# Attention rounds of a fused kernel on TensorE: where the 64x64 products sit in the array, and when they are issued

**Profiler page.** One profiled execution on the slowest core, in us unless ns is written; L12 is line 12 of the kernel. 1 busy time (PEld: TensorE's weight loads), 2 busy tenths in 40 slices (PEclk: granted clock), 3 DMA queues, 4 the chain that ended last, 5 costly groups with the idle time before them and its releaser, 6 DMA issues.

```text
span 1678.8 us, 29062 instructions
## 1 busy us (share of the span) xinstructions
PE 1630.9 (97%) x11028; PEld 1586.9 (95%) x11028; DVE 1105.7 (66%) x1607; ACT 805.1 (48%) x1301; POOL 439.3 (26%) x582
## 2 busy tenths in 40 slices
PE   6999999999999999999999999999999999999999
PEld 6999988999989999999999999999999999999999
DVE  5444556576586659456744858669579578688585
ACT  2222333354444445344433556466475475575563
POOL 7877766203460454145134000000000000000000
PEclk9999999999999999999999999999999999999999
DMA  7799899889998998998899887787777787778675
GB/s 193 243 297 322 265 331 337 286 291 326 340 325 298 330 344 309 318 322 320 293 350 330 294 302 286 243 303 284 249 300 278 238 311 267 266 300 277 236 290 171
DMA packets 153386, 489.50 MB, mean 292 GB/s; under 512 B 18080, under 2 KB 68768, under 8 KB 124192
## 3 DMA queue, kind: packets, MB, share of 16 engines
q1 hardware_dynamic: 134368, 457.76, 78.3%
q10 hardware_dynamic: 18880, 29.89, 5.7%
HBM read 406.32 MB, written 81.26 MB: 290 GB/s over the span
## 4 chain that ended last, share of the span: by engine, by line
PE 66%; DMA 11%; POOL 8%; issue 5%; DVE 3%; SPq 1%; ACT 1%; POOLq 0%; DVEq 0%; ACTq 0%
PE banks L806 12%; PE banks L808 11%; PE banks L807 11%; PE banks L828 10%; PE banks L830 10%; PE banks L829 10%; POOL raw L598 3%; POOL prep_early L607 2%; DMA ring<-w_in_split 2%; DMA out_dram<-y 2%; DMA w_in_split<-prep_b 2%; DMA w_in_split<-prep_a 2%; POOL prep_early L605 2%; DMA raw<-pieces_dram 1%; DVE split_lo L1535 1%
## 5 line engine op out<-in xcount | busy, mean ns | idle before, releaser
L806 PE MATMUL banks<-combo_hi,ring 128*128 128x384 f32 x1512 | 519.1, 343 | 18.0 <-DMA ring<-w_in_split 8.6
L808 PE MATMUL banks<-combo_hi,ring 128*128 128x384 f32 x1512 | 507.8, 336 | 0.0
L807 PE MATMUL banks<-combo_lo,ring 128*128 128x384 f32 x1512 | 507.3, 336 | 0.0
L828 PE MATMUL banks<-split_hi,ring 128*128 128x384 f32 x1092 | 366.2, 335 | 6.8 <-DVE split_lo L1535 4.9
L830 PE MATMUL banks<-split_hi,ring 128*128 128x384 f32 x1092 | 364.9, 334 | 0.0
L829 PE MATMUL banks<-split_lo,ring 128*128 128x384 f32 x1092 | 364.9, 334 | 0.0
L806 PEld LDWEIGHTS banks<-combo_hi,ring 128*128 128x128 f32 x1512 | 285.2, 189 | 28.0 <-DMA ring<-w_in_split 11.9
L807 PEld LDWEIGHTS banks<-combo_lo,ring 128*128 128x128 f32 x1512 | 285.4, 189 | 0.0
L808 PEld LDWEIGHTS banks<-combo_hi,ring 128*128 128x128 f32 x1512 | 285.2, 189 | 0.0
L1068 ACT ACTIVATE chain<-banks 128x384 f32<-128x384 f32 x324 | 156.6, 488 | 226.9 <-PE banks L808 221.5
L1535 DVE TENSOR_TENSOR split_lo<-g,split_hi 128x768 fp32r<-128x768 f32 x234 | 231.4, 993 | 35.7 <-ACT split_hi L1145 33.9
(11 more groups left out here) (121 smaller groups left out, 2110.1 us busy)
## 6 DMA issues: line engine op xcount, KB each, us to landing
ring<-w_out_split SPq DMA_DIRECT2D x119, 1024.0 KB, 6.6
ring<-w_in_split SPq DMA_DIRECT2D x108, 1024.0 KB, 6.8
ring<-w_in_split SPq DMA_DIRECT2D x108, 768.0 KB, 7.1
ring<-w_out_split SPq DMA_DIRECT2D x35, 512.0 KB, 5.6
raw<-pieces_dram SPq DMA_DIRECT2D x136, 128.0 KB, 5.1
tile_in<-q_k_dram ACTq DMA_DIRECT2D x44, 384.0 KB, 6.2
w_in_split<-weights SPq DMA_DIRECT2D x36, 256.0 KB, 3.7
w_in_split<-prep_early SPq DMA_DIRECT2D x36, 256.0 KB, 3.5
```

Of the source, the lines that this page charges most:

```text
L806: pe.matmul(ps, w_lo, hi, start=first and k == 0, stop=False, skip_group_check=more)
L807: pe.matmul(ps, w_hi, lo, start=False, stop=False, skip_group_check=more)
L808: last = pe.matmul(ps, w_hi, hi, start=False, stop=k == 1, skip_group_check=more)
L828: pe.matmul(ps[:, j, :], w_lo, hi, start=first and k == 0, stop=False, skip_group_check=more)
```

**Timings so far.**

| | us |
|---|---|
| median of 3 runs | 1690.16 |
| lowest, highest | 1686.97, 1693.98 |
| the profiled execution, its own time | 1680.63 |
| its span | 1678.8 |
| TensorE busy in the span | 1630.9 (97%) |
| VectorE, ScalarE, GpSimd busy | 1105.7, 805.1, 439.3 |

**Task.**

```
scores = q_c @ k_c.T / 8                  # per batch, head and chunk: 64 x 64
attn   = exp(scores - rowmax);  attn /= rowsum + 1e-9
x      = attn @ v_c                       # tokens x 512
h      = sigmoid(x @ w_gate) * (x @ w_val);  x = h @ w_out           # 512 -> 1536 -> 512
h      = x @ w_in; g = 0 below -1, h above 1, else (h + 1)^2 / 4;  y = g @ w_out2   # 512 -> 2048 -> 512
```

**Patch.** Three things are changed together, from round 4 on.

1. In `scores` and `mix` the array's row half is now the chunk's parity and its column half the head, in both. `mix` thereby uses all four quarters in turn. The host lays q, k and v out to fit; a round's results are then plain 384-column rows, so `x_raw`, `x2_scratch` and the output need no interleaved halves, `save_x` and `make_x_hi` are one ACT instruction instead of two, `make_x_lo` is one DVE instruction instead of two, and a first-stage tile is stored by one DMA instead of two.
2. `scores(a)` stands directly in front of `mix(a - 1)` in TensorE's order, both in the passes and in the first stage. Scores use columns 0 to 191 of banks 0 and 1, mixes 192 to 383. In the passes the transposes go to bank 3. `shift` now waits for the mix before it (`mixed_done`) and for its copy (`x_saved`) ahead of its first read.
3. DVE's and ACT's orders in the passes are changed to fit: `shift` ahead of `gated1` and `add11`, `normalize` ahead of `gated21` and `tile_sums`, `exponentiate` ahead of `tanh1`.

```diff
-        def mix_ps(h):
-            return banks[h * CH:(h + 1) * CH, h, 0:N]
+        scores_ps, mix_ps = banks[:, 0:2, 0:N // 2], banks[:, 0:2, N // 2:N]
...
+        def round_tr(a):
+            return bank(0) if a < 2 * NR + 8 else bank(3)
...
             def scores(a):
                 pe.wait_ge(qk_loaded[a % 2], DMA * ((a - NR) // 2 + 1))
-                if a <= 2 * NR:
-                    pe.wait_ge(x_lo_ready, x_parts(a - 1))
-                else:
-                    pe.wait_ge(x_saved, 2 * (a - 2 * NR))
+                if a == NR:
+                    pe.wait_ge(x_lo_ready, NR)
+                elif a < 2 * NR + 8:
+                    pe.wait_ge(probs_t_copied, a)
...
-                    for h in range(2):
-                        for c in range(2):
-                            rows, at = slice(h * CH, (h + 1) * CH), (2 * b + c) * CH
-                            last = pe.matmul(scores_ps[c * CH:(c + 1) * CH, h, b * CH:(b + 1) * CH],
+                    for c in range(2):
+                        for h in range(2):
+                            rows, at = slice(c * CH, (c + 1) * CH), (2 * b + h) * CH
+                            last = pe.matmul(scores_ps[h * CH:(h + 1) * CH, c, b * CH:(b + 1) * CH],
...
             def transpose_probs(a):
+                if a > 2 * NR + 8 and a % 8 == 0:
+                    pe.wait_ge(y12_ready, (a - 2 * NR) // 8 - 1)
...
             def mix(a):
-                for c in range(GROUP):
-                    for h in range(2):
-                        rows, cols = slice(h * CH, (h + 1) * CH), slice(c * CH, (c + 1) * CH)
-                        last = pe.matmul(mix_ps(h)[:, cols], v_in[rows, cols], probs[rows, cols], start=True, stop=True)
+                for b in range(GROUP // 2):
+                    for c in range(2):
+                        for h in range(2):
+                            rows, at = slice(c * CH, (c + 1) * CH), (2 * b + h) * CH
+                            last = pe.matmul(mix_ps[h * CH:(h + 1) * CH, c, b * CH:(b + 1) * CH],
+                                             v_in[rows, at:at + CH], probs[rows, at:at + CH], start=True, stop=True)
...
-                        if third % 5 == 4 and third // 5 < 12:
-                            scores(NR + third // 5)
                         if third % 5 == 2 and 0 < third // 5 <= 12:
                             transpose_probs(NR + third // 5 - 1)
+                        if third % 5 == 3 and third // 5 < 12:
+                            scores(NR + third // 5)
                         if third % 5 == 3 and 0 < third // 5 <= 12:
                             mix(NR + third // 5 - 1)
...
+                    if attends and u <= 8:
+                        scores(round_of(p + 1, u - 1))
                     if attends and 2 <= u <= 9:
                         mix(round_of(p + 1, u - 2))
                     unit(p, u, one)
                     unit(p, u, two)
-                    if attends and u <= 8:
-                        scores(round_of(p + 1, u - 1))
...
             def save_x(a):
-                for h in range(2):
-                    into = x_raw[h * CH:(h + 1) * CH, r // 2:4:2, r % 2, hf * (N // 2):(hf + 1) * (N // 2)]
-                    act.activation(into.rearrange("p h (c s) -> p h c s", s=HALF), by_chunk(mix_ps(h)), ACT.Copy)\
-                       .then_inc(x_saved, 1)
+                into = x_raw[:, 2 * hf + r // 2, r % 2, :]
+                act.activation(into.rearrange("p (c n) -> p c n", c=2), mix_ps, ACT.Copy).then_inc(x_saved, 1)
...
             def shift(a):
+                dve.wait_ge(mixed_done, a)
+                if a > 2 * NR:
+                    dve.wait_ge(x_saved, a - 2 * NR)
                 dve.reduce_max(by_rows, scored, axis=AX_X).then_inc(max_done, 1)
...
+                    if attends and 1 <= u <= 8:
+                        shift(round_of(p + 1, u - 1))
                     if u and u % 2 == 0:
                         gated1(p, u // 2 - 1)
-                    if u in (5, 9):
-                        tile_sums(p, (u - 5) // 4)
                     add11(p, u)
-                    if attends and 1 <= u <= 8:
-                        shift(round_of(p + 1, u - 1))
-                    if u and u % 2 == 0:
-                        gated21(p, u // 2 - 1)
                     if attends and 1 <= u <= 8:
                         normalize(round_of(p + 1, u - 1))
+                    if u and u % 2 == 0:
+                        gated21(p, u // 2 - 1)
+                    if u in (5, 9):
+                        tile_sums(p, (u - 5) // 4)
```

More of the change, by code:

```diff
@@ L13 @@
 CH = 64
-HALF = 32
 GROUP = 6
@@ L491, in load_x2 @@
                 if k == 0:
-                    sp.wait_ge(x2_tile_stored, 2 * DMA * TILES)
+                    sp.wait_ge(x2_tile_stored, DMA * TILES)
                 else:
@@ L841, in output @@
                 elif p + 1 < MLP1:
[L842 removed]
+                    pe.wait_ge(x_saved, round_of(p + 1, 8) - 2 * NR)
                 else:
[L844 removed]
+                    pe.wait_ge(x_saved, round_of(p, 8) - 2 * NR)
                 out_pair(p, 1, 0)
@@ L976, in copy_probs_t @@
                 act.wait_ge(probs_t_done, a + 1)
-                act.activation(way.probs, way.tr if a < NR else bank(0), ACT.Copy).then_inc(probs_t_copied, 1)
+                act.activation(way.probs, way.tr if a < NR else round_tr(a), ACT.Copy).then_inc(probs_t_copied, 1)
             def make_first_x_hi(a, way):
@@ L987, in make_x_hi @@
                 act.wait_ge(mixed_done, a + 1)
-                for h in range(2):
-                    act.activation(x_hi(1, a - NR)[h * CH:(h + 1) * CH, :], mix_ps(h), ACT.Copy).then_inc(x_hi_ready, 1)
+                act.activation(x_hi(1, a - NR).rearrange("p (c n) -> p c n", c=2), mix_ps, ACT.Copy).then_inc(x_hi_ready, 1)
                 load_v(a + 1)
@@ L1027, in save_x2 @@
                 if t:
-                    act.wait_ge(x2_tile_stored, 2 * DMA * t)
+                    act.wait_ge(x2_tile_stored, DMA * t)
                 for j in (1, 3):
                     act.wait_ge(out_bank_done, t * KT + j + 1)
-                    act.activation(by_half(x2_tile[:, j, :]), by_chunk(out_ps[j]), ACT.Copy, scale=0.5).then_inc(x2_saved_act, 1)
+                    act.activation(x2_tile[:, j, :], out_ps[j], ACT.Copy, scale=0.5).then_inc(x2_saved_act, 1)
             def store_x2(t):
@@ L1035, in store_x2 @@
                 act.wait_ge(x2_saved_dve, 2 * (t + 1))
[L1036 to L1039, removed]
+                act.dma_start(x2[:, t, :, 0:N], x2_tile[:, :, :]).then_inc(x2_tile_stored, DMA)
             def combo_part(p, k):
@@ L1128, in split_part @@
                 if at == 0:
-                    act.wait_ge(x2_tile_stored, 2 * DMA * TILES)
+                    act.wait_ge(x2_tile_stored, DMA * TILES)
                 if at == 2:
@@ L1239, in _ @@
                         copy_chain(p, u, 1)
+                    if attends and 1 <= u <= 8:
+                        exponentiate(round_of(p + 1, u - 1))
                     if u % 2:
                         tanh1(p, u - 1)
-                    if attends and 1 <= u <= 8:
-                        exponentiate(round_of(p + 1, u - 1))
                     if u % 2:
@@ L1361, in make_x_lo @@
             def make_x_lo(a):
-                dve.wait_ge(x_hi_ready, x_parts(a))
-                for h in range(2):
-                    rows = slice(h * CH, (h + 1) * CH)
-                    dve.tensor_tensor(x_lo(1, a - NR)[rows, :], mix_ps(h), x_hi(1, a - NR)[rows, :].bitcast(F32),
-                                      op=ALU.subtract).then_inc(x_lo_ready, 1)
+                dve.wait_ge(x_hi_ready, a + 1)
+                lo, hi = (x(1, a - NR).rearrange("p (c n) -> p c n", c=2) for x in (x_lo, x_hi))
+                dve.tensor_tensor(lo, mix_ps, hi.bitcast(F32), op=ALU.subtract).then_inc(x_lo_ready, 1)
             def gated(m):
@@ L1388, in save_x2 @@
                 if t:
-                    dve.wait_ge(x2_tile_stored, 2 * DMA * t)
+                    dve.wait_ge(x2_tile_stored, DMA * t)
                 for j in (0, 2):
                     dve.wait_ge(out_bank_done, t * KT + j + 1)
-                    dve.tensor_scalar(by_half(x2_tile[:, j, :]), by_chunk(out_ps[j]), 0.5, None, ALU.mult).then_inc(x2_saved_dve, 1)
+                    dve.tensor_scalar(x2_tile[:, j, :], out_ps[j], 0.5, None, ALU.mult).then_inc(x2_saved_dve, 1)
             def x_sum(p, n):
@@ L1399, in x_sum @@
                 else:
-                    dve.wait_ge(x_saved, 16 * (p + 1))
+                    dve.wait_ge(x_saved, 8 * (p + 1))
                 if n == 0:
@@ L1610, in _ @@
                         add22(p, u - 1)
-                    if u and u % 2 == 0:
-                        gated1(p, u // 2 - 1)
-                    if u in (5, 9):
-                        tile_sums(p, (u - 5) // 4)
-                    add11(p, u)
                     if attends and 1 <= u <= 8:
@@ L1618, in _ @@
```

(27 more changed lines are left out.)

25 lines of the change are left out of this document (8 added, 17 removed).

**After the run.** Change in run time: -0.87%.

The changed kernel took 1675.5 us in the median of 12 runs (1665.7 to 1681.0), the kernel before 1687.6 us in 12 runs (1682.2 to 1698.6). The ratio is 0.9913, with a 95% interval of 0.9887 to 0.9939: 14.7 us less by the ratio, 12.1 by the medians. The forecast was 17 us, 1.0%. The profiled execution's span is 1673.5 us, near its kernel's median, while that of before (1678.8, 1680.6 us with what lies around it) was quicker than all of its kernel's 12 runs; the two traces differ by only 5.3 us. I therefore use them for where time went, and the timed runs for how much.

The account below looks back on a forecast made before the run. TensorE and the supply of weights were taken to run neck and neck in passes 0 to 3. Gains of 5.5 + 13 less 1.5 us made 17, so 1690.2 became 1673 us, own range 1662 to 1683, wider range 1656 to 1685.

Parts of the forecast that it names:

- The steps on TensorE: Scores and mixes: new quarter order, one joint group, no late copy; 36 us of TensorE's time saved in all.
- The quarters: Mixes: four quarters in turn make a mix cover 0.58 instead of 0.92 us, 15 us over 44 rounds.
- One entry and exit less: Scores and mix in one group: 0.35 us saved in each round.
- the late copy's end: Mixes after odd iterations: the 0.37 us wait for ACT's copy gone in all 15 rounds, 5.6 us.
- The rival in which the quarters don't matter: Mixes stay at 0.92 us, TensorE saves 21 us, 14 us remain: 1676 us; chance 0.10.
- The supply: Passes 0 to 3: DMA transfers and prepared weight pieces cap what is kept of TensorE's saving, 5.5 + 13 us.
- the signs that the prediction named for it: Units of passes 1 to 3: DMA share 0.97 or more, and TensorE's ring waits well above 6.5 us.
- The two terms: Gain kept under the supply limit: 5.5 us in first stage and pass 0, 13 us in passes 1 to 3.
- The bounds that I set on either side: Passes 1 to 3: at least 3 us kept if only waits shrink, at most all 20.7 us.
- The term for new waits: Passes: a few late loads of v, together with late copies, cost 1.5 us.
- The rival with v as the bound: Mixes woven into passes wait for v's load; at loads of 9.3 us on average, 1700 us; chance 0.08.
- The full-supply rival: Passes 0 to 3: the supply follows fully and all 36 us are kept, 1654 us; chance 0.17.

Follow-up runs that it names:

- two_quarters: Changed kernel with mix's products ordered as six of two opposite quarters in turn, then six of the other two; ratio to the kernel before 0.9935.
- spread: Changed kernel with the SP queue handing out weight preparations more thinly in passes 0 to 3, same work and results; 1659.6 us, ratio to the kernel before 0.9840.
- small_pieces: Changed kernel moving second-block pieces for 16 of 128 partitions only, passes 5 to 10 loading first-block weights; ratio to the kernel before 0.9799.
- rows_first: Changed kernel with the row half changing at every product and the column half at every second, in scores and mixes; ratio to the kernel before 0.9929.
- the pair without pieces: Kernel before and changed kernel, both without the second block's weight preparation, passes 5 to 10 loading first-block weights instead; 1666.6 and 1642.2 us.

**Why the prediction was right.**

**The steps on TensorE** held. The group costs 1.07 us (predicted 1.08). The quarters took the mixes to scores' pace, and `two_quarters` shows the cause. One entry and exit less and the late copy's end are in the timeline and the waits. The first stage gained 9.0 us where 8.3 was forecast; the prediction says that TensorE waits for nothing there, but short waits, 1.7 us in all, did stand in 40:205 of before and are gone. The rival in which the quarters don't matter is out.

**The supply** took more than half, as forecast, and by the mechanism forecast: ring waits of 29.1 us against 6.5, about the 36 us minus what was kept. Of the signs that the prediction named for it, the ring waits came, but a DMA share of 0.97 only in pass 2 (0.95 in passes 1 and 3). The two terms were, as far as the traces tell, each somewhat too kind. For first stage and pass 0 I kept 5.5 of 15.2 us; the trace keeps 2.1 at the first transposes of pass 1, though the SP queue's wait for TensorE did fall by the 6 us that I had named as the reserve. For passes 1 to 3 I kept 13 of 20.7. The traces differ by 5.3 us in all, which would leave only 3 of these, but the timed runs, 12 to 15 us in all, leave 10 or more; I trust the latter, so how the sum divides between the two terms stays open. That 12 to 15 came so near to 17 is in part luck: 13 us was the DMA engines' idle share, and that was no measure of room. The share stayed at 0.95 to 0.97 while the rate rose from 325 to 332 GB/s to 340 to 346, and `spread` moved 355 GB/s in 205:311 at a share of 0.96. Room and order of issue both held the supply: `small_pieces` won two thirds of the 0.0172 with fewer bytes, `spread` 12 us with another order alone. The bounds that I set on either side (3 and 20.7) were right to be wide.

**The term for new waits**, 1.5 us, was 1.0 for the copy and nothing for v in this trace (up to 2.3 us in that of `rows_first`). The rival with v as the bound had no part: those loads took 7.3 us in the median and 7.8 at most in 680:765, against 7.8 and 8.7 before.

**The full-supply rival** (all 36 us kept, 1654) came about in passes 1 to 3 only where the competing transfers are gone: 24 us in all between the pair without pieces. What I had not seen is how little of this needed new bandwidth. Handing out the same preparations at other places brought some half of the lost saving back.

**What to carry to other kernels.**

- When TensorE is at 97% and the DMA engines at 95% in the same stretch, price a saving on TensorE twice: what the engine saves, and what the transfers in that stretch let through. Here four tenths were kept. A short total of waits for the slower partner doesn't show room, nor does a busy share under 100% measure it.
- Look at the order of the queue that feeds both. After an engine gets faster, hand out the background work again: it was worth 1 us on balance before the change and 12 us after it.
- Products of 64 rows and 64 columns should go through all four quarters of the array in turn, and small products of one shape belong in one group: 0.34 and 0.35 us for each round of twelve here.

**What the hardware showed that I had not expected.**

As far as these runs go, the order of the quarters mattered only by their number. Four in turn, with the row half changing at every or at every second product, covered 25.4 us for the 1056 instructions of the scores; two opposite ones in turn in the mixes, with the row half changing at every one, 40.2. By the rule that I weighed in the prediction (the Trainium skill, "TensorE: Matmul & The Clock Gate", Part 3) the last would have overlapped best; the measurement decides against it for these shapes.
